# Attention of batches 1 to 3 laid step by step into the chunks of the first MLP

**Trace summary.** The page is one execution under the profiler, slowest core; times in us unless marked ns, Lnnn a source line. Parts: engine busy times, 40 slices in busy tenths (PEclk is TensorE's granted clock), DMA queues, the critical chain, the costliest instruction groups (busy, mean ns, idle before and its releaser), DMA issues.

```text
span 1077.9 us, 17244 instructions
## 1 busy us (share of the span) xinstructions
PE 1001.4 (93%) x5952; PEld 903.7 (84%) x5952; DVE 476.7 (44%) x1199; ACT 418.1 (39%) x983; POOL 203.6 (19%) x209
## 2 busy tenths in 40 slices
PE   5777677999999999999999999999999999999993
PEld 4666666989999899999999878999999999999992
DVE  3677664232332433323445464545454545454311
ACT  4677774223433334234344431433333333333110
POOL 3455453000100200202002021203030303030301
PEclk9899887999999999999999998999999999999997
DMA  6677857910000100101023153736353535453201
GB/s 153 152 177 163 181 137 238 377 38 1 34 29 1 61 1 1 61 1 51 21 80 112 59 161 113 207 114 188 108 171 109 176 109 177 119 157 99 77 13 49
DMA packets 171822, 115.19 MB, mean 107 GB/s; under 512 B 90111, under 2 KB 147455, under 8 KB 171744
## 3 DMA queue, kind: packets, MB, share of 16 engines
q1 hardware_dynamic: 162864, 86.78, 29.5%
q0 software_dynamic: 8880, 27.43, 7.3%
HBM read 80.39 MB, written 35.75 MB: 108 GB/s over the span
## 4 chain that ended last, share of the span: by engine, by line
PE 83%; DMA 4%; issue 3%; DVE 3%; ACT 2%; SPq 2%; POOL 2%; ACTq 0%; POOLq 0%; DVEq 0%
PE bank L1575 20%; PE bank L1604 20%; PE bank L1483 19%; PE bank L1498 19%; DMA w_raw<-moe_w_out 2%; DMA w_raw<-moe_w_in 1%; PE bank L1519 1%; POOL W L659 1%; PE bank L1420 1%; PE bank L1405 1%; PE bank L1428 1%; ACT qT L767 1%; PE bank L1512 1%; PE bank L1442 1%; ACT prob L779 1%
## 5 line engine op out<-in xcount | busy, mean ns | idle before, releaser
L1604 PE MATMUL bank<-We,hs 128*128 128x512 f32 x960 | 234.4, 395 | 1.8 <-DVE hs L1157 1.8
L1575 PE MATMUL bank<-xe,We 128*128 128x320 f32 (+1 forms) x1440 | 229.8, 315 | 0.0
L1575 PEld LDWEIGHTS bank<-xe,We 128*128 128x128 f32 x1440 | 220.1, 188 | 8.3 <-issue 0.2
L1483 PE MATMUL bank<-xs,W 128*128 128x384 f32 x1152 | 221.8, 342 | 1.7 <-DVE xs L1041 1.7
L1498 PE MATMUL bank<-W,gs 128*128 128x512 f32 x864 | 214.1, 393 | 0.0
L1483 PEld LDWEIGHTS bank<-xs,W 128*128 128x128 f32 x1152 | 205.1, 190 | 6.9 <-issue 1.9
L1604 PEld LDWEIGHTS bank<-We,hs 128*128 128x128 f32 x960 | 179.0, 190 | 36.1 <-issue 1.9
L1498 PEld LDWEIGHTS bank<-W,gs 128*128 128x128 f32 x864 | 160.8, 188 | 29.6
L874 ACT ACTIVATE hs<-bank 128x320 fp32r<-128x320 f32 (+2 forms) x128 | 55.1, 436 | 273.2 <-PE bank L1575 267.2
L1157 DVE SCALAR_TENSOR_TENSOR hs<-bank,hs 128x320 fp32r<-128x320 f32 (+2 forms) x128 | 62.1, 490 | 222.3 <-ACT hs L874 222.2
L1220 DVE TENSOR_TENSOR gate<-bank,gate 128x384 f32<-128x384 f32 x96 | 53.4, 556 | 140.1 <-ACT gate L892 139.9
(11 more groups left out here) (164 smaller groups left out, 809.9 us busy)
## 6 DMA issues: line engine op xcount, KB each, us to landing
raw<-moe_w SPq DMA_DIRECT2D x128, 256.0 KB, 3.0
x_by_expert<-x SPq DMA_DIRECT2D x8, 1320.0 KB, 16.1
xg<-x_by_expert SPq DMA_DIRECT2D x160, 64.0 KB, 2.4
q_raw<-q SPq DMA_DIRECT2D x32, 144.0 KB, 2.8
k_raw<-k SPq DMA_DIRECT2D x32, 144.0 KB, 4.3
out<-x SPq DMA_DIRECT2D x6, 768.0 KB, 7.3
v_even<-v SPq DMA_DIRECT2D x32, 128.0 KB, 2.6
v_odd<-v SPq DMA_DIRECT2D x32, 128.0 KB, 2.7
```

The lines of the kernel that those rows point to most:

```text
L1483: ins = nc.tensor.matmul(h_ps[c % 2][:, 0:TG], w_in_s[:, wl, c, d], xs[:, xl, d], start=(d == 0 and wl + xl == 0), stop=(d == DC - 1 and x ...
L1575: ins = nc.tensor.matmul(h_bank(k, c, h)[:, 0:w], entry(max(k, 0), c, 0, wl)[:, d * P:(d + 1) * P], x[:, xl, d, h * w:(h + 1) * w], start= ...
L1604: ins = nc.tensor.matmul(ye_ps[SMALL if k == 0 else t][:], h_buf(k, c, hl)[:, t * P:(t + 1) * P], entry(max(k, 0), c, 1, wl), start=(c == ...
```

**Timings so far.**

| what | value |
|---|---|
| time, median of 3 (lowest to highest) | 1073.03 us (1072.48 to 1073.62) |
| profiled execution: time, span | 1079.6 us, 1077.9 us |
| PE busy over the span | 93% |
| PE busy, 100 to 150 us (attention) | 33.97 of 50 us |
| PE busy, 300 to 350 us (first MLP) | 50.00 of 50 us |
| DVE busy, ACT busy, 300 to 350 us | 14.36 us, 16.86 us |
| gate multiplies (one to a chunk) from 264 to 336 us | 16 in 72 us |
| one DVE row maximum of a step (128x384) | 0.553 us |
| one ACT copy of transposed probabilities (128x384) | 0.479 us |
| one ACT sigmoid of a chunk (128x384) | 0.492 us |
| one DVE gate multiply, one DVE low part (128x384) | 0.557 us, 0.556 us |
| one ACT high part (128x384) | 0.525 us |

**Computes.**

```python
# attention: 4 batches, 8 heads, 576 positions, head size 64, window 64
scores = np.where((rel >= 0) & (rel < 64), scale * (q @ k.T), -1e9)
attn = exp(scores - max) / (sum + 1e-9)
x = (attn @ v)                          # 2304 tokens x 512
# dense MLP, 512 -> 2048 -> 512
h = x @ w_in
x = (h * (1.0 / (1.0 + np.exp(-1.702 * h)))) @ w_out
# experts: logits and noise pick two of eight; 512 -> 1024 -> 512 with relu
noisy = x @ w_gate + log1p(exp(x @ w_noise)) * noise
out[rows of e] += weight * (relu(x[rows of e] @ w1[e]) @ w2[e])
```

**Change tried.** Only the 12 steps of batch 0 stay ahead of the MLP. The other 36 are laid into the chunks of groups 0 to 3, one step in a chunk: 12 in group 0, and 8 each in groups 1 to 3 from chunk 6 on. The rest of the MLP's weights is split in group 0, in 256 KB pieces with two buffers. x is kept as a ring of two batches, q, k and v have a single set of buffers after the head, and a step has one bank each for scores, transposes and outputs. The sigmoid becomes an exponential on ACT, and an addition of 1, a reciprocal and the multiplication on DVE. The zeroing transfers are issued from ACT's queue.

```diff
+RUNS = {0: (HEAD, 24, 0), 1: (24, 32, 6), 2: (32, 40, 6), 3: (40, 48, 6)}
+def step_at(g, c):
+    if g not in RUNS:
+        return None
+    lo, hi, first = RUNS[g]
+    n = lo + c - first
+    return n if lo <= n <= hi + 2 else None
...
 # ACT
+            def step_first(g, c):
...
+                if n < hi:
+                    if m == 0 and u > HEAD_UNITS:
+                        turned(u, 2)
+                    exps(n)
+                if m and lo < n <= hi:
+                    copy_pT(n - 1)
...
+                    step_first(g, c)
                     act.wait_ge(hidden, n + 1)
                     after(act, g_low, n - 1)
-                    nc.scalar.activation(gate[c % 2][:], h_ps[c % 2][:, 0:TG], ACT.Sigmoid, scale=1.702).then_inc(sigmoided, 1)
+                    nc.scalar.activation(gate[c % 2][:], h_ps[c % 2][:, 0:TG], ACT.Exp, scale=-1.702).then_inc(gate_exped, 1)
                     if c < FC - 1:
                         high_of_gate(n, c)
...
+                    step_last(g, c)
+                    if g == 0:
+                        for j in w_jobs_of(c):
+                            high_of_w(j)
+                        if 1 <= c < 1 + ZEROED:
+                            zero(c - 1)
 # DVE
+            def step_first(g, c):
...
+                if n < hi:
+                    if m == 0 and u > HEAD_UNITS:
+                        turned(u, 3)
+                    mask_scores(n)
+                if n >= lo + 3:
+                    copy_o(n - 3)
...
+                if n < hi:
+                    invert(n)
...
+                    step_first(g, c)
+                    dve.wait_ge(gate_exped, n + 1)
+                    nc.vector.tensor_scalar_add(gate[c % 2][:], gate[c % 2][:], 1.0).then_inc(gate_plus, 1)
+                    dve.wait_ge(gate_plus, n + 1)
+                    nc.vector.reciprocal(gate[c % 2][:], gate[c % 2][:]).then_inc(gate_inverted, 1)
+                    dve.wait_ge(gate_inverted, n + 1)
                     nc.vector.tensor_tensor(gate[c % 2][:], h_ps[c % 2][:, 0:TG], gate[c % 2][:], ALU.mult).then_inc(gated, 1)
 # PE
+                    step_start(g, c)
                     up(g, c, n)
...
                     if c >= 2:
-                        down(n - 2, c - 2, g)
+                        down(n - 2, c - 2, g, c)
```

More of the change, by code:

```diff
@@ L58 @@
 SMALL = ET
+RING = 2 * S
+STEPS_A = UNITS * GROUPS
+HEAD_UNITS = PAIRS
+HEAD = HEAD_UNITS * GROUPS
+RUNS = {0: (HEAD, 24, 0), 1: (24, 32, 6), 2: (32, 40, 6), 3: (40, 48, 6)}
+JOBS = 2 * FC
+HEAD_JOBS = 2 * HEAD_UNITS
 def after(eng, sem, value):
@@ L65, in after, with set_of, loads_of_set, set_free @@
     eng.wait_ge(sem, value)
+def step_at(g, c):
[4 more added lines that the diff above has]
+    return n if lo <= n <= hi + 2 else None
+def set_of(u):
+    return u % 2 if u < HEAD_UNITS else 0
+def loads_of_set(u):
+    return u // 2 + 1 if u < HEAD_UNITS else u - 1
+def set_free(u):
+    return (u - 1 if u <= HEAD_UNITS else u) * GROUPS
+def prob_of(n):
+    return n % 3 if n < HEAD else n % 2
+def prob_free(n):
+    return n - 2 if n < HEAD + 2 else n - 1
+def turned_by(n):
+    u, m = divmod(n, GROUPS)
+    return 2 * u + (1 if m == 0 and u < UNITS else 0) + (2 if m else 0)
+def w_target(j):
+    if j < HEAD_JOBS:
+        return 0, j
+    if j < 3 * HEAD_JOBS:
+        c = (j - HEAD_JOBS) // 2
+        return (1, c) if (j - HEAD_JOBS) % 2 == 0 else (0, HEAD_JOBS + c)
+    return 1, j - 2 * HEAD_JOBS
+def w_jobs_of(c):
+    if c < HEAD_JOBS:
+        return HEAD_JOBS + 2 * c, HEAD_JOBS + 2 * c + 1
+    return (2 * HEAD_JOBS + c,)
+def w_ready(m, c):
+    return [w_target(j) for j in range(JOBS)].index((m, c)) + 1
 def job(k, c, m):
@@ L101, in build, with sx, sa, a_skip_to @@
         x_space = ctx.enter_context(ExitStack())
-        xT = x_space.enter_context(nc.sbuf_tensor("xT", [P, DC, N], F32))
-        phase_a = ctx.enter_context(ExitStack())
[L104 to L116, removed]
+        def sx(name, shape):
+            return x_space.enter_context(nc.sbuf_tensor(name, shape, F32))
+        xT = sx("xT", [P, DC, RING])
+        mask = sx("mask", [P, GB, P])
+        q_raw = sx("q_raw", [TP, TT, P])
+        k_raw = sx("k_raw", [TP, TT, P])
+        qT = [sx("qT0", [P, BLOCKS, 2, QB])]
+        kT = [sx("kT0", [P, QB + S])]
+        v_even = [sx("v_even0", [P, 2, 4, DH])]
+        probT = [sx("probT0", [P, GB * P])]
+        phase_a = ctx.enter_context(ExitStack())
+        a_used = [0, 0]
+        def sa(name, shape):
+            n = 1
+            for x in shape[1:]:
+                n *= x
+            a_used[0] += -(-n * 4 // 32) * 32
+            return phase_a.enter_context(nc.sbuf_tensor(name, shape, F32))
+        def a_skip_to(at):
+            assert at >= a_used[0], (at, a_used[0])
+            a_used[1] += 1
+            if at > a_used[0]:
+                sa(f"a_skipped{a_used[1]}", [P, (at - a_used[0]) // 4])
+        v_odd = [sa("v_odd0", [P, 2, 5, DH])]
+        prob = [sa(f"prob{i}", [P, GB, P]) for i in range(2)]
+        probT.append(sa("probT1", [P, GB * P]))
         mx = sa("mx", [P, 2, GB])
@@ L121, in build @@
         rden = sa("rden", [P, 2, GB])
+        XS_AT = 11264
+        a_skip_to(XS_AT)
+        qT.append(sa("qT1", [P, BLOCKS, 2, QB]))
+        kT.append(sa("kT1", [P, QB + S]))
+        v_even.append(sa("v_even1", [P, 2, 4, DH]))
+        v_odd.append(sa("v_odd1", [P, 2, 5, DH]))
+        GATE_AT = XS_AT + 2 * DC * TG * 4
+        a_skip_to(GATE_AT)
+        prob.append(sa("prob2", [P, GB, P]))
+        X2T_AT = GATE_AT + 6 * TG * 4 + GT * RW * 4
+        a_skip_to(X2T_AT)
+        w_raw = [sa(f"w_raw{i}", [P, WB // 2]) for i in range(2)]
         phase_a.close()
@@ L357, in by_quadrant, with w_dst, w_src @@
             return ap.rearrange("p (c k i) -> p k c i", c=DC, i=Q)
[L359 to L363, removed]
+        def w_dst(j, l):
+            m, c = w_target(j)
+            return w_out_s[:, l, c, :] if m else w_in_s[:, l, c]
+        def w_src(j):
+            ap = w_raw[j % 2][:]
+            return ap if w_target(j)[0] else ap.rearrange("p (d n) -> p d n", d=DC)
         def entry(k, c, m, l):
@@ L479, in attention_loads @@
[L479 to L488, removed]
+                    sp.dma_start(v_even[i][:, h], v_v[u, h, 0:4 * P, :].rearrange("(m p) d -> p m d", p=P)).then_inc(v_loaded[i], 16)
+                    sp.dma_start(v_odd[i][:, h, 1:5], v_v[u, h, QB:S, :].rearrange("(m p) d -> p m d", p=P)).then_inc(v_loaded[i], 16)
@@ new lines, in load_w, with step_loads @@
+            def load_w(j):
+                after(sp, raw_low, j - 1)
+                m, c = w_target(j)
+                src = w_out_v[:, c, :] if m else w_in_v[:, :, c * P:(c + 1) * P]
+                sp.dma_start(w_src(j), src).then_inc(raw_loaded[j % 2], 16)
+            def step_loads(n):
+                u, m = divmod(n, GROUPS)
+                if m == 0 and HEAD_UNITS + 2 <= u + 1 < UNITS:
+                    load_k(u + 1)
+                if m == 1 and u > HEAD_UNITS:
+                    load_v(u)
+                if m == 2 and u + 2 < UNITS:
+                    load_q(u + 2)
@@ L493, in _ @@
             load_q(2)
[L494 to L513, removed]
+            for u in range(HEAD_UNITS):
+                load_v(u)
+                load_w(2 * u)
+                load_w(2 * u + 1)
+                load_k(u + 2)
+                if u + 3 <= HEAD_UNITS + 1:
+                    load_q(u + 3)
+                if u == 0:
+                    for k in range(DC):
+                        rows_k = slice(k * Q, (k + 1) * Q)
+                        sp.dma_start(wg[rows_k, :, 0:E], w_gate.rearrange("(k c i) e -> k i c e", k=DC, c=DC)[k]).then_inc(wg_loaded, 16)
+                        sp.dma_start(wg[rows_k, :, E:LG], w_noise.rearrange("(k c i) e -> k i c e", k=DC, c=DC)[k]).then_inc(wg_loaded, 16)
+                    sp.dma_start(noise_sb[:], noise.rearrange("(t p) e -> p t e", p=P)).then_inc(noise_loaded, 16)
@@ L515, in load_job @@
+            load_v(HEAD_UNITS)
+            for c in range(FC):
+                for j in w_jobs_of(c):
+                    load_w(j)
+                if HEAD + c < RUNS[0][1]:
+                    step_loads(HEAD + c)
+            for n in range(RUNS[0][1], STEPS_A):
+                step_loads(n)
+            sp.wait_ge(o_copied, STEPS_A)
             def load_job(n, e):
@@ L642, in _, with norm, low_of_w @@
             nc.gpsimd.memset(mask[:, 0, 0:QB], NEG).then_inc(consts_ready, 1)
-            def norm(n, m):
+            def norm(n):
                 pool.wait_ge(inverted, n + 1)
                 pool.wait_ge(exped, n + 1)
[L648 to L664, removed]
+                nc.gpsimd.tensor_tensor(prob[prob_of(n)][:], prob[prob_of(n)][:],
+                                        rden[:, n % 2, :, None].to_broadcast([P, GB, P]), ALU.mult).then_inc(normed, 1)
+            def low_of_w(j):
+                pool.wait_ge(raw_high, j + 1)
```

(289 more changed lines are left out.)

234 lines of the change are left out of this document (120 added, 114 removed).

**Forecast.** The prediction took attention to bound the start, and a loop through DVE and ACT to pace chunks with a step afterwards. It summed 1073 - 115 + 208 = 1166 us, with a range from 1045 to 1210 us.

**Outcome.** Change in run time: +17.0%.

| | before | after |
|---|---|---|
| time, median | 1072.76 us (1068.32 to 1073.62) | 1258.94 us (1254.15 to 1261.82) |
| ratio, 95% interval | | 1.170 (1.165 to 1.175) |
| span of the profiled execution | 1077.9 us | 1254.5 us |
| first `up` matmul | 173.44 us | 57.20 us |
| PE busy over the span | 93% | 84% |

A forecast was written before the change was run, and what follows sets the result against it.

The forecast's parts named there:

- The direction: Whole kernel: predicted slower, at 1166 us against 1073; chance of slower 0.63.
- a wide reciprocal on DVE: In the gate: 384 columns estimated at some 2.5 us, from about 6 ns a column more.
- the loop: Through DVE and ACT in a chunk with a step, low part to high part: about 9.2 us with reciprocal and hand-overs.
- What leaves the front: Attention ahead of the MLP: twelve units at 9.55 us move behind the first up matmul, so about 115 us leave.
- the sum of what comes back: In the MLP's chunks: 208 us return, from 169 with steps, 24 without steps and 15 for routing.
- the chunks with a step: 36 MLP chunks holding a step: each goes from 4.5 to about 9.2 us, so 169 us come back.
- the routing work: On DVE, formerly hidden: adds perhaps 15 us.
- the chunks without a step: 60 MLP chunks: they turn DVE-bound near 4.9 us, 0.4 us more each, 24 us in all.
- The way to the other side: MLP chunks: reciprocal about 0.5 us, loop 7.2, 97 us back, others nothing: about 1055 us; chance of faster 0.33.
- PE's work for a step: On PE in a chunk with a step: about 2.1 us; 36 would cost 75 us and save 40.

**Why the prediction was wrong.**

**The direction and the main cause were right.** The kernel was forecast slower because a wide reciprocal on DVE would enter the loop of every chunk. It takes 2.553 us for 384 columns where 2.5 had been estimated. It is the main cause of the 186 us: with the reciprocal and the addition replaced by two more passes on ACT, and all else of the change kept, the kernel took 1116.09 us instead of 1258.94, which gives back 143 us. Put alone into the kernel before, the new gate cost 76 us (1154.54 against 1078.24).

**What leaves the front was right.** 115 us were forecast for twelve units of 9.55 us; the first `up` matmul came 116 us earlier (173.44 to 57.20 us).

**The step that failed is the sum of what comes back:** 208 us were forecast, some 285 came, and the time lay 49 us above the upper end of the range. By the distances from gate to gate, 194 us came back in the chunks with a step (35 of the 36, the first lies ahead of the first gate), where 169 had been forecast, and 91 us in the 60 other chunks, where 39 had been: 24 for a slower gate and 15 for the routing work. So the larger part of the miss, 52 of 77 us, lies in the chunks without a step. Its terms:

- **The chunks without a step** were priced at 0.4 us each and 15 us for all routing. The 0.4 us was right for the plain chunk (4.60 us against 4.19 before), but the chunks that hold something else cost more. In the kernel before, the new gate alone made these 60 chunks 52 us longer, and 24 of that came in group 5, which also holds work for the expert stage (90.4 us against 66.7). In the changed kernel groups 4 and 5 took 17 and 29 us more than before. The routing work was given other places there: in group 4, without steps, chunk 8, where PE waits for DVE's assignment before it ranks the rows, took 10.8 us, and 6.0 us in the kernel with the gate alone and the old places. No run moved the routing by itself. The chunks behind the last step of a group, up to the next group's first gate, took 31 us more, where the gate alone cost 7. The last steps' transposes and products with v are still done in them, which had no price.
- **The chunks with a step** had one price of 9.2 us. The ordinary one took 8.46 us, less than that. But eleven steps are the first of a unit whose k is turned in the chunk itself, and such chunks took 9.1 to 13.9 us, 11.8 on average. The loop was written down as mask to low part, within one step, and left out that at a unit's start the copies of turned q, PE's turning of k, their copies and PE's scores come ahead of the mask, through single buffers. With these copies left out such chunks took 9.2 us and the kernel 1230.58 us, 28 us less. In groups 1 to 3, which have routing and steps in the same chunks, chunk 8 took 11.5, 12.2 and 13.9 us (the last begins a unit as well), and with those copies left out still 11.5 to 13.1.
- **PE's speed** had no term in the sum. In the first MLP its granted clock was 1.00 before, with PE busy throughout, and 0.90 after, with PE busy 551.5 of 702.7 us. With the gate on ACT it was 0.96, and PE was busy 42 us less. How much of this the kernel's time felt was not separated; it is a part of the 143 us above, by an estimate from the two busy times 42 us at most.

**The way to the other side did not come.** It took the 17 ns between a reciprocal and a multiply of three columns as a fixed cost and the loop as 7.2 us, for about 1055 us. Even with no reciprocal on DVE, and an ordinary chunk of 6.20 us, the kernel took 1116 us. PE's work for a step was forecast well, at 2.1 us: in that kernel a chunk with a step in which PE was busy throughout took 6.16 us, 2.0 more than the 4.19 without one. Missing in both sums are the waits at the first step of a unit and what the chunks behind a step still hold: with the reciprocal moved and the copies of turned q and k left out, the kernel still took 1100.56 us, 24 us above the kernel before, with loads of v into their single buffer on the chain.

**What to carry to other kernels.**

A share of busy time does not tell whether an operation hides: DVE was busy 14 of 50 us, and 2.55 us more in each chunk of 4.19 us still made it the pace, since it stands in a chain that leaves DVE and comes back once a chunk. Before a function such as the sigmoid is split over engines, price its wide form by the slope of the narrow one in the trace, and add up the whole loop, with the other engine's share. Price the chunks that hold other work by themselves as well: a plain chunk lost 0.4 us here, but the 60 chunks without a step lost 91 us together. And where work is laid piecewise into a loop, price the first piece of a unit by itself: its inputs are handed over between engines there, and single buffers put these handovers one behind the other.

**What the runs showed of the hardware.**

The reciprocal on DVE goes at 6.2 ns a column (2553 ns at 384, 176 ns at 3), where the multiply of the same shape takes 557 ns. The Trainium skill, page "VectorE: DVE Perf Modes", section "First, the fixed hardware budget", says that a reciprocal runs there as an iterative divide, with a repeat count of 8; the measured slope fits a divide that takes several cycles an element.

The addition of 1 over 384 columns (L1402) took 0.355 us on average in group 4, which has no steps, and 0.744 us in group 0. The timeline of the changed kernel shows it once behind the start of POOL's multiplication and once ahead of it (start us, us, engine, line):

```profile
136.17 0.83 POOL L758 TENSOR_TENSOR prob<-prob,rden 128x384 f32<-128x384 f32 x1 [0.59 <-DVE rden L1159]
136.46 0.76 DVE L1402 TENSOR_SCALAR gate<-gate 128x384 f32<-128x384 f32 x1 [0.37 <-ACT gate L1053]
...
148.84 0.36 DVE L1402 TENSOR_SCALAR gate<-gate 128x384 f32<-128x384 f32 x1
148.92 0.96 POOL L758 TENSOR_TENSOR prob<-prob,rden 128x384 f32<-128x384 f32 x1 [5.08 <-DVE rden L1159]
```

In the first case POOL ends at 137.00 us and the addition at 137.22 us: 0.54 us of its time lies beside POOL's. In the second it starts first and takes 0.36 us, although POOL runs beside it. The Trainium skill, page "SBUF — State Buffer", section "SBUF: two separate sides", says that DVE in a 2-port mode and GpSimd hold a shared pair of ports as an exclusive lock, that whoever starts first has it for the whole instruction, and that the other one blocks. The trace agrees with that, though no run took POOL's work away. In the chunks with a step in group 0 the addition took 0.36 us in the first of a unit and 0.75 to 0.76 in the others, so there it adds 0.4 us to the loop. In the last four chunks of group 0, beside POOL's split of the weights, it took 0.94 to 1.18 us.
